# Half query tiles of two heads in one block-diagonal maxima product

**Trace summary.** How to read it: one execution, slowest core, us unless ns; L and a number is a source line. 1 busy time by engine, 2 the same in 40 slices (tenths; PEclk the granted TensorE clock), 3 DMA queues, 4 the chain that set the end, 5 groups by cost and what they waited for, 6 DMA issues and landing times.

```text
span 659.6 us, 12301 instructions
## 1 busy us (share of the span) xinstructions
PE 651.3 (99%) x4028; PEld 640.3 (97%) x4028; DVE 408.1 (62%) x642; ACT 397.4 (60%) x740; POOL 401.8 (61%) x354
## 2 busy tenths in 40 slices
PE   8899999999999999999999999999999999999998
PEld 7799999999999999999999999999999999999997
DVE  8787888888887853878688767874433232223222
ACT  7888989888988887667465447764433222222220
POOL 6677797979788684989645455986344422222221
PEclk9999999999999999999999999999999999999999
DMA  6656766675576511312200001222212010001001
GB/s 179 184 154 179 192 181 180 179 213 169 160 188 173 149 44 43 83 65 80 49 0 0 0 16 49 81 65 64 65 65 65 17 48 0 0 0 48 1 1 48
DMA packets 35365, 57.32 MB, mean 87 GB/s; under 512 B 7467, under 2 KB 12662, under 8 KB 35318
## 3 DMA queue, kind: packets, MB, share of 16 engines
q1 hardware_dynamic: 35318, 56.72, 30.4%
HBM read 33.29 MB, written 2.40 MB: 54 GB/s over the span
## 4 chain that ended last, share of the span: by engine, by line
PE 93%; DMA 2%; DVE 2%; SPq 1%; ACT 1%; issue 1%; POOL 0%; DVEq 0%; ACTq 0%
PE pH L586 10%; PE py L601 10%; PE pH L585 10%; PE py L600 10%; PE py L602 10%; PE pH L587 10%; PE pm L500 6%; PE po L529 6%; PE ps L514 6%; PE po L530 5%; PE po L531 5%; PE ps L515 5%; DVE part_max L862 1%; SPq L327 1%; DMA k_pack<-kP 1%
## 5 line engine op out<-in xcount | busy, mean ns | idle before, releaser
L1140 POOL TENSOR_TENSOR gl<-fg,gh 128x384 fp32r<-128x384 f32 x96 | 97.3, 1013 | 162.0 <-ACT gh L794 158.5
L868 DVE TENSOR_REDUCE part_max<-pm 128x1 f32<-128x384 f32 x225 | 117.4, 549 | 29.6 <-PE pm L500 28.6
L971 DVE RECIPROCAL fr<-fd 128x384 f32<-128x384 f32 x48 | 122.5, 2552 | 19.2 <-ACT fd L779 18.2
L586 PE MATMUL pH<-xl,win_h 128*128 (+1 forms) x384 | 128.3, 334 | 0.0
L587 PE MATMUL pH<-xh,win_l 128*128 (+1 forms) x384 | 128.3, 334 | 0.0
L585 PE MATMUL pH<-xh,win_h 128*128 (+1 forms) x384 | 128.3, 334 | 0.0
L602 PE MATMUL py<-gh,wout_l 128*128 128x384 f32 x384 | 128.3, 334 | 0.0
L600 PE MATMUL py<-gh,wout_h 128*128 128x384 f32 x384 | 128.3, 334 | 0.0
L601 PE MATMUL py<-gl,wout_h 128*128 128x384 f32 x384 | 128.3, 334 | 0.0
L1073 POOL TENSOR_TENSOR pl<-p,ph 128x576 fp32r<-128x576 f32 x64 | 91.3, 1433 | 39.5 <-ACT p L703 39.5
L697 ACT ACTIVATE ph<-ps 128x576 fp32r<-128x576 f32 x144 | 93.6, 650 | 27.3 <-PE ps L515 23.7
(11 more groups left out here) (86 smaller groups left out, 1266.4 us busy)
## 6 DMA issues: line engine op xcount, KB each, us to landing
kh<-k_hi SPq DMA_DIRECT2D x58, 144.0 KB, 3.1
w_raw<-w_in SPq DMA_DIRECT2D x32, 256.0 KB, 2.7
w_raw<-w_out SPq DMA_DIRECT2D x32, 256.0 KB, 2.6
q_raw<-qT SPq DMA_DIRECT2D x16, 288.0 KB, 3.1
k_pack<-kP SPq DMA_DIRECT2D x16, 288.0 KB, 3.2
v_raw<-v SPq DMA_DIRECT2D x16, 288.0 KB, 3.6
kl<-k_pack SPq DMA_DIRECT2D x32, 144.0 KB, 2.4
q<-q SPq DMA_DIRECT2D x16, 144.0 KB, 2.5
```

The costliest lines, as they stand in the source:

```text
L586: pe.matmul(out, hi, xb, start=False, stop=False)
L868: dve.tensor_reduce(part_max[:, par, j:j + 1], pm[:, at % 2, 0:MC], AX.X, ALU.max).then_inc(m_read, 1)
L971: dve.reciprocal(fr[:, b, :], fd[:, b, :]).then_inc(r_ready, 1)
```

**Timings so far.**

| | value |
|---|---|
| time, median of 3 | 661.15 us |
| span of the profiled execution | 659.6 us |
| PE busy | 651.3 us (99%) |
| DVE busy | 408.1 us (62%) |
| ACT busy | 397.4 us (60%) |
| POOL busy | 401.8 us (61%) |
| granted TensorE clock in every slice | 9 (90% or more) |
| transfers issued by SyncE | 56.72 MB, 30.4% of 16 engines |

**Reference program.**

```python
q_pool = q.reshape(B, H, S // factor, factor, D).mean(axis=3)
scores = scale * np.matmul(q_pool, k.transpose(0, 1, 3, 2))
scores = scores - np.max(scores, axis=-1, keepdims=True)
attn = np.exp(scores)
attn = attn / (np.sum(attn, axis=-1, keepdims=True) + 1e-09)
return np.matmul(attn, v).astype(np.float32)
...
h = x @ w_in                                     # layer 1
sp = np.where(h > 20.0, h, np.log1p(np.exp(np.minimum(h, 20.0))))
x = (h * np.tanh(sp)) @ w_out
h = x @ w_in2                                    # layer 2
g = np.where(h > 0.0, h, alpha * (np.exp(np.minimum(h, 0.0)) - 1.0))
return (g @ w_out2).astype(np.float32)
```

**Modification.** For a pair of heads (even head n, odd head n+1, from head 2 on) the half-filled fifth query tile of both is handled by one set of three products: `q_mix` holds the last 64 queries of the even head in its upper rows and left columns and those of the odd head in its lower rows and right columns, zeros elsewhere, and `k_mix` holds the high keys of the even head above those of the odd one. The odd head then has 12 maxima products of its own, the even head 15, the last three of them mixed. The maxima of the odd head's last tile are kept by `turn_row` of the even head. `k_mix` and `q_mix` are filled by new transfers. Products are made and reduced in groups of two (both PSUM banks), and the turning of a row is placed behind `split_ahead`. The scratch size of dynamic DMA is set to 4096. With `GROUPS` and `FIRST_GROUPS`, the mixed groups of an even head (its groups 6 and 7) come at `kt` 0 and 1 of the head before it.

```diff
 
 WARM_FIRST, WARM_EARLY, WARM_ROW = 20, 8, 3
 FIRST_ORDER = ((0, 3), (6, 9), (12, 13), (1, 2), (4, 5), (7, 8), (10, 11), (14,))
-EARLY_CHUNKS = (3, 4)
-EARLY_SPLIT = 2
-FIRST_CHUNKS = (((2, 0), (3, 2), (0, 1), (0, 1), (1, 0), (1, 1), (0, 0), (2, 0), (2, 1)), ((1, 0), (2, 0), (2, 0), (1, 0), (1, 1), (2, 1), (1, 0), (1, 0), (2, 0)), ((2, 1), (2, 0), (1, 0), (1, 0), (1, 1), (1, 0), (1, 1), (1, 0), (2, 1)))
-CHUNKS = ((1, 0), (2, 0), (1, 1), (0, 0), (1, 1), (2, 1), (1, 0), (1, 0), (2, 1))
-SPLIT_PLACE = (2, 1, 0, 1, 2, 1, 1, 2, 1)
+EARLY_GROUPS = (2, 2)
+EARLY_SPLIT = 1
+FIRST_GROUPS = (1, 2, 1, 1, 1, 1, 1, 1, 1)
+GROUPS = ((1, 1, 0, 1, 1, 1, 1, 1, 1), (1, 1, 0, 1, 0, 1, 1, 0, 1))
 INVERT_AT = 4
 
 
...
         def score_ap(n, kt):
             return score_bank(n, kt)[:, :, 0:HQ]
 
-        def step_chunks(n):
-            return FIRST_CHUNKS[n] if n < len(FIRST_CHUNKS) else CHUNKS
-
-        def chunks_at(n, kt, late):
-
-            counts = step_chunks(n)
-            begun = sum(EARLY_CHUNKS) + sum(sum(map(sum, step_chunks(h))) for h in range(n))
-            begun += sum(map(sum, counts[:kt])) + (counts[kt][0] if late else 0)
-            for c in range(begun, begun + counts[kt][late]):
-                head = 1 + c // NCH
+        def step_groups(n):
+            return GROUPS[n % 2] if n else FIRST_GROUPS
+
+        def mixes(n):
+
+            return n > 1 and n % 2 == 0
+
+        def borrows(n):
+
+            return n > 1 and n % 2 == 1
+
+        def group_total(n):
+            return NCH // 2 - 1 if borrows(n) else NG
+
+        def groups_at(n, kt):
+
+            begun = sum(EARLY_GROUPS) + sum(sum(step_groups(h)) for h in range(n)) + sum(step_groups(n)[:kt])
+            for at in range(begun, begun + step_groups(n)[kt]):
+                head = 1
+                while head < HEADS and at >= group_count(head + 1, 0):
+                    head += 1
                 if head < HEADS:
-                    yield head, c % NCH
-
-        def chunk_count(n, j):
-
-            return NCH * (n - 1) + j
+                    yield head, at - group_count(head, 0)
+
+        def group_count(n, g):
+
+            return sum(group_total(h) for h in range(1, n)) + g
+
+        def mixed(n, g):
+
+            return mixes(n) and 2 * g >= NCH - 3
+
+        def group_chunks(g):
+
+            return range(2 * g, min(2 * g + 2, NCH))
 
         def at_step(table, task, n, kt):
             return table[task][n % 2] == kt
...
                     for part, cols in k_halves:
                         move(kh[m % 3][to, cols], k_hi[part, :]).then_inc(kh_spread, 16)
 
+            def spread_k_mix(m):
+                sp.wait_ge(k_rounded, m + 1)
+                if m > 3:
+                    sp.wait_ge(m_filled, group_count(m - m % 2 - 2, NG))
+                for part, cols in k_halves:
+                    move(k_mix[low if m % 2 else top, cols], k_hi[part, :]).then_inc(k_mixed, 16)
+
+            def spread_q_mix(m):
+                sp.wait_ge(ql_done, m)
+                sp.wait_ge(preset_mix, 1)
+                if m > 3:
+                    sp.wait_ge(m_filled, group_count(m - m % 2 - 2, NG))
+                rows, at = (low, D) if m % 2 else (top, 0)
+                move(q_mix[rows, at:at + D], q_hi[low, HQ - D:HQ]).then_inc(q_mixed, 16)
+
             def spread_kl(m):
                 sp.wait_ge(kl_done, m + 1)
                 sp.wait_ge(kl_preset[m % 2], 1)
...
 
             def spread_row(m):
                 par = m % 2
-                sp.wait_ge(q2_preset[par], 1)
+                sp.wait_ge(q2_preset[m % 2], 1)
                 sp.wait_ge(max_ready, m)
-                sp.dma_start(q2[par][D:D + 1, :].bitcast(F32).rearrange("o (t c) -> o t c", c=P),
-                             row_turned[0:QT, par, :]).then_inc(row_spread, 16)
+                whole = SQ // P if borrows(m) else QT
+                sp.dma_start(q2[par][D:D + 1, 0:whole * P].bitcast(F32).rearrange("o (t c) -> o t c", c=P),
+                             row_turned[0:whole, par, :]).then_inc(row_spread, 16 if borrows(m) else 32)
+                if borrows(m):
+                    sp.dma_start(q2[par][D:D + 1, whole * P:SQ].bitcast(F32),
+                                 row_turned[whole:whole + 1, par, D:2 * D]).then_inc(row_spread, 16)
 
             def gather_sums(m):
                 par, pair = m % 2, m // 2
...
             spread_kh(2)
             spread_q2(1)
             spread_q1(2)
+            spread_k_mix(2)
+            spread_q_mix(2)
             load_w(w_in[0][0], 0, 0, 0)
             next_q(3)
             load_kp(3)
...
                 if n % 2 == 0 and n > 0:
                     gather_inv(n // 2 - 1)
                 if n + 3 < HEADS:
+                    spread_k_mix(n + 3)
                     spread_kh(n + 3)
                 if n % 2 == 0 and n > 0:
                     spread_inv(n // 2 - 1)
                 if n + 3 < HEADS:
                     spread_q1(n + 3)
+                    spread_q_mix(n + 3)
                 if n + 4 < HEADS:
                     next_q(n + 4)
                     load_kp(n + 4)
...
                     if t in (2, QT - 1):
                         mm.then_inc(row_built, 1)
 
-            def max_chunk(n, j):
-
-                at, (t, c) = chunk_count(n, j), divmod(j, 3)
-                wait(pe, m_read, at - 1)
-                if j == 0:
+            def max_group(n, g):
+
+                at = group_count(n, g)
+                if g == 0:
                     pe.wait_ge(kh_spread, 64 * (n + 1))
                     pe.wait_ge(q1_spread, 64 * (n + 1))
-                pe.matmul(pm[:, at % 2, 0:MC], q1[:, n % 3, t * P:t * P + P], kh[n % 3][:, c * MC:c * MC + MC],
-                          start=True, stop=True).then_inc(m_filled, 1)
+                if mixed(n, g):
+                    pe.wait_ge(k_mixed, 64 * (n // 2))
+                    pe.wait_ge(q_mixed, 32 * (n // 2))
+                wait(pe, m_read, at)
+                for bank, j in enumerate(group_chunks(g)):
+                    t, c = divmod(j, 3)
+                    keys = slice(c * MC, c * MC + MC)
+                    if mixed(n, g):
+                        mm = pe.matmul(pm[:, bank, 0:MC], q_mix[:, :], k_mix[:, keys], start=True, stop=True)
+                    else:
+                        mm = pe.matmul(pm[:, bank, 0:MC], q1[:, n % 3, t * P:t * P + P], kh[n % 3][:, keys],
+                                       start=True, stop=True)
+                mm.then_inc(m_filled, 1)
 
             def scores(n, kt):
                 par = n % 2
                 if kt == 0:
 
-                    wait(pe, row_spread, 16 * (n + 1))
+                    wait(pe, row_spread, 32 * (n + 1))
                     wait(pe, kl_spread, 32 * (n + 1))
                     wait(pe, q2_spread, 16 * (n + 1))
                 wait_scored(pe, n, kt - 2)
...
                     nxt = ahead(n, kt)
                     if nxt is not None:
                         scores(*nxt)
-                    for head, j in chunks_at(n, kt, 0):
-                        max_chunk(head, j)
+                    for head, g in groups_at(n, kt):
+                        max_group(head, g)
                     pv(n, kt)
-                    for head, j in chunks_at(n, kt, 1):
-                        max_chunk(head, j)
 
 
             def g1(layer, t, f, u):
...
 
                 wait(act, q_summed, n + 1)
 
                 wait(act, q1_spread, 64 * n)
+                wait(act, q_mixed, 16 * (n - 2))
                 act.activation(q_hi[:, :], q_sum[:, :], ACT.Copy).then_inc(qh_done, 1)
 
             def copy_second_head():
...
                 act.wait_ge(kp_in[n % 2], 16 * (n // 2 + 1))
                 wait(act, kl_done, n)
                 wait(act, kh_spread, 64 * n)
+                wait(act, k_mixed, 32 * (n - 2))
                 if n == 1:
                     act.wait_ge(first_half, 2)
                 act.activation(k_hi[:, :], k_pack[:, n % 2, :], ACT.Copy).then_inc(k_rounded, 1)
...
                 dve.tensor_reduce(part_max[:, 0, first:first + step * (wide - 1) + 1:step], first_banks(g)[:, 0:wide, 0:MC],
                                   AX.X, ALU.max).then_inc(first_read, 1)
 
-            def max_chunk(n, j):
-                at, par = chunk_count(n, j), n % 2
+            def max_group(n, g):
+                at, par, chunks = group_count(n, g), n % 2, group_chunks(g)
                 dve.wait_ge(m_filled, at + 1)
-                dve.tensor_reduce(part_max[:, par, j:j + 1], pm[:, at % 2, 0:MC], AX.X, ALU.max).then_inc(m_read, 1)
-                if j == NCH - 1:
-                    dve.wait_ge(m_read, at + 1)
+                dve.tensor_reduce(part_max[:, par, chunks[0]:chunks[-1] + 1], pm[:, 0:len(chunks), 0:MC],
+                                  AX.X, ALU.max).then_inc(m_read, 1)
+
+            def turn_if_last(n, g):
+                if g == group_total(n) - 1:
+                    dve.wait_ge(m_read, group_count(n, g) + 1)
```

(60 more changed lines are left out.)

**Outcome.** Change in run time: +7.7%.

| | before | after |
|---|---|---|
| time, median | 661.05 us | 712.27 us (709.04 to 713.03) |
| ratio | 1 | 1.0768, 95% interval 1.0751 to 1.0784 |
| span of the profiled execution | 659.6 us | 707.3 us (its time: 709.04 us) |
| mean granted TensorE clock | 0.9 or more in every slice | 0.973 over the span |
| PE busy | 99% | 94% |

The kernel is 51 us slower. First, what TensorE waited for after the change: line, releaser, us in total, times, longest.

The account below looks back on a forecast made before the run. TensorE was taken to set the time in attention. 661 + 42 for stalls - 3.6 for removed products + 1 for the banks gave 700 us; 3 us for the clock made it 703 us, range 686 to 719 us.

Parts of the forecast that it names:

- The late transfer: TensorE before an even head's mixed products: stalls about 6.3 us for mixed queries; six pairs 38 us, the first about 4.
- The clock: TensorE's granted clock, 1.0 before: 3 us added in case pauses of 6 us lower it, which no row shows.
- The products removed: TensorE in attention: seven head pairs lose three maxima products each, 21 at 0.17 us, saving 3.6 us.
- The bank scheme: Maxima groups fill both banks, so TensorE must wait until the previous group is read; 1 us allowed.
- strongest way to the other side: SyncE's queue has unseen slack, mixed queries arrive in time, only removed products count: 658 us; chance of faster 0.07.

**Why the prediction was right.**

The main cause of the 51 us: TensorE stands still seven times, 31.2 us in all, before the first mixed product of an even head, since the next odd head's queries arrive 2.5 to 6.1 us after it wants them; and behind six of these pauses it works at half its clock for a while, which costs another 11.4 us. With the one 16 KB transfer of the mixed queries issued ahead of eight others the kernel took 678.7 instead of 712.3 us.

- **The late transfer.** The prediction added up SyncE's queue, found the mixed queries landing 6.3 us after the need, and took six such pauses and a first one of 4 us, 42 us. It was right in kind and in place; measured 31.2 us. The mis-sized terms, in one pause of the trace: the transfer landed 1.8 us after its issue (149.86 to 151.69), not 2.5, and the queue from the low keys to that issue took 10.6 us, as was forecast, but TensorE wanted the product 7.4 us after the low keys (139.25 to 151.69 - 5.03 = 146.66), not 6.7. So this pause was 5.0 us, not 6.3. The first two, 2.5 and 3.3 us, were short, where only one had been counted as short; the other five took 4.0 to 6.1 us, 5.1 on average. With the transfers as they were and only the mixed products moved one key step later, the pauses shrank to 19.4 us and the time to 699.0 us.
- **The clock.** Allowed 3 us, because no row of before had such a pause; measured 11.4 us: with TensorE kept busy by idle products through delays that were no shorter, the kernel took 700.6 us at a clock of 0.999. The windows show 0.5 for 4.5 us of work behind a pause of 5.3 us, and no fall behind the pause of 2.5 us. The page "TensorE: Matmul & The Clock Gate" of the Trainium skill, section "HAM oscillation — how this bites in real kernels", reckons the loss as half the time at 1.2 GHz; the trace gives a little less, 2.0 us of those 4.5, since the products came every 0.24 us there and every 0.13 us at full clock.
- **The products removed.** Forecast 3.6 us by 0.17 us each. With groups of two and nothing mixed the kernel took 662.9 us, and with the 21 products gone and still no new transfer 657.1 us: 5.7 us. The sign was right, the term small by 2 us; the groups that VectorE no longer reads are a possible reason, which no run separates.
- **The bank scheme.** Groups over both banks were allowed 1 us; alone, without mixing, they cost 2.1 us.
- **Not in the sum at all.** The prediction counted the new transfers only in what they do to the mixed queries. Issued on top of the groups, with no product reading what they bring, they cost 7.9 us (670.8 us against 662.9 us): the input of the keys, the inverses and the queries come later to ScalarE and GpSimd.

The terms measured singly give 2.1 + 7.9 - 5.7 + 31.2 + 11.4 = 46.9 of the 51.2 us. The pauses are those of the profiled execution, which took 709.04 us, 48.0 more than before, so that 1.1 us is left there and 4.3 us to the median. That the terms simply add is not shown; waits for low keys and the row, 4.5 us in the trace of after, may overlap with the 7.9 us. The forecast of 703 us was near in part by luck: a pause term too large by 11 us stood against a clock term too small by 8 us and a queue term of 7.9 us left out. Its strongest way to the other side, a queue with unseen slack, did not come about.

**Where the gain went.** It exists: 657.1 us, ratio 0.9947, when the products are gone and no transfer is added (leaving out the maxima of the odd heads' last 64 queries). Every version that mixes properly was slower than before; the best took 669.8 us, and 670.8 and 671.0 us are not clearly apart from it. The transfers fill SyncE's queue, and whichever is put first, another is late. With the mixed queries ahead of eight other transfers (678.7 us) TensorE waited for a later head's own queries, 11.5 us. With them early for odd heads alone and that later head's products one step later (669.8 us) it waited for the row of maxima, 5.4 us. With this row issued first as well (671.0 us) it waited 6.8 us for VectorE, which waited for the sums. With the mixed queries alone issued by ScalarE the kernel took 670.8 us. With all three transfers of a head issued there it took 685.4 us: TensorE waited 12.6 us for VectorE, which waited for ScalarE, and the clock was halved behind five of these six pauses.

**What to carry to other kernels.**

Before a product is made to depend on data of a later tile, write down when that tile's last transfer is issued in the queue and when the product is wanted: here 3 steps were missing for a product that saves 0.17 us. Count the issues of a queue like the busy time of an engine, here 0.4 to 0.6 us each; when it is back to back, a new small transfer delays all behind it. Price a pause of TensorE with the slow stretch that may follow it, here from pauses of 2 us on, and look for the cheapest repair in the order of the queue, which here gave 33 of 51 us.

**What the runs showed of the hardware.**

An issue costs the engine that makes it: on SyncE 0.39 to 0.62 us each in the stretch shown, on ScalarE 0.47 to 0.58 us, in which no activation ran. With all three mixed transfers of a head on ScalarE the kernel took 685.4 us, with one of them 670.8 us. The Trainium skill ("Trainium Kernel Development and Optimization", section "Key Constraints") says that issuing from several engines saves only the sequencer's issue time; here the runs show the other side, that the time is then taken from the new issuer: with ScalarE nearly full one issue per head there still paid (670.8 against 712.3 us), and three cost 14.5 us more than one.

The clock fell inside the pause of 5.3 us, but behind the pause of 3.3 us it fell only after TensorE had begun again (at 76.9):

```profile
76.00:77.00 1.00, 0.10 (x1) 1.00 0.27 46
77.00:78.00 1.00, 1.00 (x6) 0.80 0.87 270
78.00:79.00 1.00, 1.00 (x6) 0.50 0.96 363
...
80.00:81.00 1.00, 1.00 (x6) 0.50 0.01 0
81.00:82.00 1.00, 1.00 (x9) 0.99 0.00 0
```

So a pause can cost clock although the clock was 1.0 when it ended. Its length alone does not settle it: with all mixed transfers issued by ScalarE the clock fell behind five pauses of 2.0 to 2.3 us and not behind a sixth of 2.1 us, and in the change it did not fall behind the one of 2.5 us.
